# Chunked attention, softplus layer and three-way-maximum layer on one core: two places for x and another split of the softplus

### What is the reference?

```python
def _attn_ref(q, k, v):                       # q, k, v: [8, 8, 576, 64] f32
    B, H, S, D = q.shape
    chunk = 64
    ...
    scores = scale * np.matmul(q_c, k_c.transpose(0, 1, 2, 4, 3))
    scores = scores - np.max(scores, axis=-1, keepdims=True)
    attn = np.exp(scores)
    attn = attn / (np.sum(attn, axis=-1, keepdims=True) + 1e-09)
    out = np.matmul(attn, v_c)
    ...

def _moe_ref(x, w_in, w_out):                 # x [4608, 512], w_in [512, 2048], w_out [2048, 512]
    h = x @ w_in
    g = np.maximum(h, 0.0) + np.log1p(np.exp(-np.abs(h)))
    return (g @ w_out).astype(np.float32)

def _moe2_ref(x, w1, w2, w3, w_out):          # w1, w2, w3 [512, 768], w_out [768, 512]
    h = np.maximum(np.maximum(x @ w1, x @ w2), x @ w3)
    return (h @ w_out).astype(np.float32)

def reference(**kwargs):
    ...
    attn_out = _attn_ref(**attn_kwargs)
    x = np.ascontiguousarray(attn_out.transpose(0, 2, 1, 3)).reshape(B * S, H * D)
    x = _moe_ref(x=x, **moe_kwargs)
    return _moe2_ref(x=x, **moe2_kwargs)
```

### What does the change do?

There are two places for x, `x_hi0`/`x_lo0` and `x_hi1`/`x_lo1`, which the tiles use in turn. ScalarE rounds each quarter from PSUM straight into the free place after its burst (`round_x`), VectorE subtracts it from the same PSUM data at blocks 5, 9, 13 and 15 (`SPLIT_AT`), and `x_next` is gone. A burst waits for `x_split` of the quarter before it, where it waited for `x_staged`. The tile loop on ScalarE and VectorE holds two tiles, so that the place is a constant. In the softplus, ScalarE makes 1 + e (`Identity` with a bias of 1) and takes the logarithm of that; VectorE computes ((1 + e) - 1) - e, subtracts it from the logarithm and adds max(h, 0); with the later `g_lo` subtraction these are four steps. Some second-stage weights wait for `h_ready` of the last tile's first block, not for its `x_split`. Hunks that only rename `x_hi` to `x_hi0` or pass `slot` on are left out.

```diff
@@ -46,9 +46,10 @@
 
 
     BURST_AT = {2: 0, 6: 1, 10: 2, 14: 3}
+    SPLIT_AT = {5: 0, 9: 1, 13: 2, 15: 3}
     TURN_AT = {0: (0, 1), 3: (1, 0), 4: (1, 1), 7: (2, 0), 8: (2, 1), 11: (3, 0), 12: (3, 1)}
     Y_SLOT = [0, 1, 2, 0]
-    assert FB == 16 and KT == 4 and MB * J == 18 and NT >= 4
+    assert FB == 16 and KT == 4 and MB * J == 18 and NT >= 5 and NT % 2 == 1
 
     y_scratch = nc.dram_tensor("y_scratch", (NT - 1, KT, P, TOK), F32, kind="Internal").ap()
 
@@ -79,23 +80,24 @@
         q_sb = sb("q_sb", [P, 2, TOK], into=ph1)
         k_sb = sb("k_sb", [P, 2, TOK], into=ph1)
         v_sb = sb("v_sb", [P, 2, CH // 2, P], into=ph1)
-        x_next = sb("x_next", [P, KT, TOK], into=ph1)
         probs = sb("probs", [P, TOK], into=ph1)
 
 
         probs_t = sb("probs_t", [P, 2, CH // 2, D], into=ph1)
+        x_hi1 = sb("x_hi1", [P, KT, TOK], F32R, into=ph1)
+        x_lo1 = sb("x_lo1", [P, KT, TOK], F32R, into=ph1)
+        expo = sb("expo", [P, 2, TOK], into=ph1)
+        logs = sb("logs", [P, TOK], into=ph1)
+        gsum = sb("gsum", [P, 2, TOK], into=ph1)
+        g_hi = sb("g_hi", [P, 2, TOK], F32R, into=ph1)
+        g_lo = sb("g_lo", [P, 2, TOK], F32R, into=ph1)
         ident = sb("ident", [P, P], into=ph1)
         row_max = sb("row_max", [P, 2, CH], into=ph1)
         row_sum = sb("row_sum", [P, CH], into=ph1)
         row_den = sb("row_den", [P, CH], into=ph1)
         row_inv = sb("row_inv", [P, 2, CH], into=ph1)
-        sb("fill", [P, 4 * TOK - P - 6 * CH], into=ph1)
-        expo = sb("expo", [P, 2, TOK], into=ph1)
-        logs = sb("logs", [P, TOK], into=ph1)
-        gsum = sb("gsum", [P, 2, TOK], into=ph1)
-        g_hi = sb("g_hi", [P, 2, TOK], F32R, into=ph1)
-        g_lo = sb("g_lo", [P, 2, TOK], F32R, into=ph1)
         ph1.close()
+        x_hi, x_lo = [x_hi0, x_hi1], [x_lo0, x_lo1]
 
 
         ph2 = ctx.enter_context(ExitStack())
@@ -180,14 +181,14 @@
         w2_hi = [wx_hi[:, i] for i in range(MB)]
         w2_lo = [wx_lo[:, i] for i in range(MB)]
         for i in range(MB):
-            blocks.append((w_out2[i], w2_hi[i], w2_lo[i], x_split, KT * NT))
+            blocks.append((w_out2[i], w2_hi[i], w2_lo[i], h_ready, FB * (NT - 1) + 1))
         wm_hi, wm_lo = {}, {}
         for u in list(range(IN_SLOTS, MB * J)) + list(range(IN_SLOTS)):
             if u < IN_SLOTS:
                 hi, lo, freed, count = win_hi[:, u], win_lo[:, u], h_ready, FB * (NT - 1) + u + 1
             else:
                 e = MB + u - IN_SLOTS
-                hi, lo, freed, count = wx_hi[:, e], wx_lo[:, e], x_split, KT * NT
+                hi, lo, freed, count = wx_hi[:, e], wx_lo[:, e], h_ready, FB * (NT - 1) + 1
@@ -360,7 +361,7 @@
                 pe.wait_ge(v_loaded[s], 16 * (2 * t + kt // 2 + 1))
                 if not first:
                     pe.wait_ge(probs_turned, 2 * (n - KT + 1))
-                    pe.wait_ge(x_staged, n - KT)
+                    pe.wait_ge(x_split, n)
                 else:
                     for a in range(2):
                         pe.wait_ge(turned_copied[a], n + 1)
@@ -384,7 +385,7 @@
                         pe.wait_ge(x_split, KT * t + kt + 1)
                     w = slice(P * kt, P * kt + P)
                     mm = product(h_ps[f % 2], win_hi[:, f, w], win_lo[:, f, w],
-                                 x_hi[:, kt], x_lo[:, kt], kt == 0, kt == KT - 1)
+                                 x_hi[t % 2][:, kt], x_lo[t % 2][:, kt], kt == 0, kt == KT - 1)
                 mm.then_inc(h_ready, 1)
 
             def output(t, f, first):
@@ -486,20 +487,13 @@
                     nc.scalar.copy(pt[0:D, a], turned_part(ps, a, 0))
                     nc.scalar.copy(pt[D:P, a], turned_part(ps, a, 1)).then_inc(turned_copied[a], 1)
 
-            def stage_x(t, kt, ahead):
+            def round_x(t, kt, slot, ahead):
                 if kt < KT - 1 or ahead:
 
                     act.wait_ge(scores_ready, KT * t + kt + 2)
                 else:
                     act.wait_ge(att_ready, KT * t + kt + 1)
-                act.wait_ge(x_split, KT * (t - 1) + kt + 1)
-                nc.scalar.copy(by_chunk(x_next[:, kt]), attended(att_ps)).then_inc(x_staged, 1)
-
-            def split_x(t):
-                act.wait_ge(h_ready, FB * t)
-                for kt in range(KT):
-                    act.wait_ge(x_staged, KT * (t - 1) + kt + 1)
-                    nc.scalar.copy(x_hi[:, kt], x_next[:, kt]).then_inc(x_hi_done, 1)
+                nc.scalar.copy(by_chunk(x_hi[slot][:, kt]), attended(att_ps)).then_inc(x_hi_done, 1)
 
             def round_g(t, f, first):
                 act.wait_ge(g_done, FB * t + f + 1)
@@ -530,8 +524,12 @@
                     nc.scalar.activation(expo[:, f % 2], expo[:, f % 2], ACT.Exp, scale=-1.0)\
                         .then_inc(expo_done, 1)
                     act.wait_ge(expo_done, n + 1)
-                    nc.scalar.activation(logs[:], expo[:, f % 2], ACT.Ln, bias=1.0)\
-                        .then_inc(logs_done, 1)
+                    if not first or f >= 2:
+                        act.wait_ge(g_split, n - 1)
+                    nc.scalar.activation(gsum[:, f % 2], expo[:, f % 2], ACT.Identity, bias=1.0)\
+                        .then_inc(plus_one, 1)
+                    act.wait_ge(plus_one, n + 1)
+                    nc.scalar.activation(logs[:], gsum[:, f % 2], ACT.Ln).then_inc(logs_done, 1)
                     if not last and f in BURST_AT:
                         kt = BURST_AT[f]
                         if kt < KT - 1:
@@ -541,13 +539,11 @@
                 if not first:
                     act.wait_ge(y_stored[0], 32 * t)
                     act.wait_ge(y_stored[2], 16 * t)
-                if not last:
-                    split_x(t + 1)
 
             def round_x0(kt):
 
                 act.wait_ge(att_ready, kt + 1)
-                nc.scalar.copy(by_chunk(x_hi[:, kt]), attended(att_ps0[kt])).then_inc(x_hi_done, 1)
+                nc.scalar.copy(by_chunk(x_hi0[:, kt]), attended(att_ps0[kt])).then_inc(x_hi_done, 1)
 
             for kt in range(KT - 1):
                 exp_probs(0, kt, probs0[kt])
@@ -624,7 +621,7 @@
                 dve.wait_ge(scores_ready, n + 1)
                 if beside:
 
-                    dve.wait_ge(x_staged, n - KT)
+                    dve.wait_ge(x_hi_done, n)
                 maxima = row_max[:, kt % 2].rearrange("p (a j) -> p a j", a=2)
                 nc.vector.tensor_reduce(maxima, scored(ps), AX_X, ALU.max).then_inc(max_done, 1)
                 dve.wait_ge(max_done, n + 1)
@@ -665,11 +662,11 @@
                         step = nc.vector.transpose(probs_t[to, :, :, q_], src[:, :, :, l])
                 step.then_inc(probs_turned, 1)
 
-            def split_x(t):
-                for kt in range(KT):
-                    dve.wait_ge(x_hi_done, KT * t + kt + 1)
-                    nc.vector.tensor_tensor(x_lo[:, kt], x_next[:, kt], x_hi[:, kt].bitcast(F32),
-                                            ALU.subtract).then_inc(x_split, 1)
+            def split_x(t, kt, slot, ps):
+                dve.wait_ge(x_hi_done, KT * t + kt + 1)
+                nc.vector.tensor_tensor(by_chunk(x_lo[slot][:, kt]), attended(ps),
+                                        by_chunk(x_hi[slot][:, kt].bitcast(F32)),
+                                        ALU.subtract).then_inc(x_split, 1)
 
             def split_g(t, f):
 
@@ -704,21 +701,21 @@
                         turn(t + 1, *TURN_AT[f])
                     if f == FB - 1 and ahead:
                         turn(t + 2, 0, 0)
+                    if not last and f in SPLIT_AT:
+                        split_x(t + 1, SPLIT_AT[f], 1 - slot, att_ps)
                     if scored_next:
                         shift(*scored_next, att_ps, probs[:], True, True)
 
 
-                    dve.wait_ge(expo_done, n + 1)
-                    nc.vector.tensor_scalar(gsum[:, b], expo[:, b], 1.0, 1.0, ALU.add, ALU.subtract)\
-                        .then_inc(rounded, 1)
-                    dve.wait_ge(rounded, n + 1)
+                    dve.wait_ge(plus_one, n + 1)
+                    nc.vector.scalar_tensor_tensor(out=expo[:, b], in0=gsum[:, b], scalar=1.0,
+                                                   in1=expo[:, b], op0=ALU.subtract,
+                                                   op1=ALU.subtract).then_inc(excess_done, 1)
+                    dve.wait_ge(excess_done, n + 1)
                     dve.wait_ge(logs_done, n + 1)
-                    nc.vector.tensor_tensor(gsum[:, b], logs[:], gsum[:, b], ALU.subtract)\
+                    nc.vector.tensor_tensor(gsum[:, b], logs[:], expo[:, b], ALU.subtract)\
                         .then_inc(rest_done, 1)
                     dve.wait_ge(rest_done, n + 1)
-                    nc.vector.tensor_tensor(gsum[:, b], gsum[:, b], expo[:, b], ALU.add)\
-                        .then_inc(log1p_done, 1)
-                    dve.wait_ge(log1p_done, n + 1)
```

(50 more changed lines are left out.)

### Where does the old version spend its time?

One profiled execution on the slowest core, in us unless ns is written; L12 is line 12 of the kernel. 1 busy time (PEld: TensorE's weight loads), 2 busy tenths in 40 slices (PEclk: granted clock), 3 DMA queues, 4 the chain that ended last, 5 costly groups with the idle time before them and its releaser, 6 DMA issues.

```text
span 1482.1 us, 21379 instructions
## 1 busy us (share of the span) xinstructions
PE 1437.3 (97%) x8368; PEld 1177.2 (79%) x8368; DVE 871.6 (59%) x1442; ACT 519.7 (35%) x893; POOL 125.9 (8%) x118
## 2 busy tenths in 40 slices
PE   5898999999999999999999999999999999999999
PEld 4677887878878788787888778888888888888887
DVE  6888888888888888888887872121212122122211
ACT  3344545544454454545444341211212121211211
POOL 6650000000000000000001930000000000000000
PEclk9899999999999999999999999999999999999999
DMA  6330111102021020201101410101010110101000
GB/s 234 96 104 30 65 34 60 43 22 72 22 72 41 24 72 22 72 25 40 58 1 60 110 31 30 57 0 57 0 57 14 42 45 12 57 0 57 14 14 28
DMA packets 38078, 70.14 MB, mean 47 GB/s; under 512 B 4224, under 2 KB 4224, under 8 KB 38016
## 3 DMA queue, kind: packets, MB, share of 16 engines
q1 hardware_dynamic: 38016, 69.22, 14.3%
HBM read 51.38 MB, written 17.83 MB: 47 GB/s over the span
## 4 chain that ended last, share of the span: by engine, by line
PE 78%; DVE 14%; ACT 4%; issue 3%; DMA 1%; DVEq 0%; SPq 0%; ACTq 0%
PE pair L330 26%; PE pair L332 25%; PE pair L331 25%; DVE gsum L719 3%; DVE gsum L716 3%; DVE gsum L722 2%; DVE probs_t L665 2%; DVE gsum L712 1%; ACT g_hi L508 1%; ACT expo L530 1%; PE pair L372 1%; ACT expo L528 1%; PE pair L344 1%; ACT logs L533 1%; DVE row_max L629 1%
## 5 line engine op out<-in xcount | busy, mean ns | idle before, releaser
L330 PE MATMUL pair<-x_hi,win_hi 128*128 128x512 f32 x1152 | 455.9, 396 | 21.0 <-DVE gsum L722 11.2
L331 PE MATMUL pair<-x_hi,win_lo 128*128 128x512 f32 x1152 | 450.7, 391 | 0.0
L332 PE MATMUL pair<-x_lo,win_hi 128*128 128x512 f32 x1152 | 450.5, 391 | 0.0
L330 PEld LDWEIGHTS pair<-x_hi,win_hi 128*128 128x128 f32 x1152 | 217.3, 189 | 74.4 <-DVE gsum L722 26.0
L332 PEld LDWEIGHTS pair<-x_lo,win_hi 128*128 128x128 f32 x1152 | 217.6, 189 | 45.9
L331 PEld LDWEIGHTS pair<-x_hi,win_lo 128*128 128x128 f32 x1152 | 217.4, 189 | 43.9
L508 ACT CAST g_hi<-gsum 128x512 fp32r<-128x512 f32 x144 | 89.3, 620 | 415.6 <-DVE gsum L722 369.3
L330 PE MATMUL pair<-g_hi,wout_hi 128*128 128x512 f32 x576 | 224.6, 390 | 3.0 <-DVE g_lo L677 3.0
L331 PE MATMUL pair<-g_hi,wout_lo 128*128 128x512 f32 x576 | 224.2, 389 | 0.0
L332 PE MATMUL pair<-g_lo,wout_hi 128*128 128x512 f32 x576 | 224.1, 389 | 0.0
L769 DVE TENSOR_TENSOR branch_max<-pair,first_branch 128x512 f32<-128x512 f32 x54 | 37.3, 691 | 294.1 <-PE pair L332 276.7
(11 more groups left out here) (73 smaller groups left out, 1338.7 us busy)
## 6 DMA issues: line engine op xcount, KB each, us to landing
q_sb<-q_dram SPq DMA_DIRECT2D x36, 256.0 KB, 3.3
k_sb<-k_dram SPq DMA_DIRECT2D x36, 256.0 KB, 3.8
v_sb<-v_dram SPq DMA_DIRECT2D x36, 256.0 KB, 3.1
out_dram<-stage SPq DMA_DIRECT2D x36, 256.0 KB, 2.0
y_scratch<-stage SPq DMA_DIRECT2D x32, 256.0 KB, 2.2
y_raw<-y_scratch SPq DMA_DIRECT2D x32, 256.0 KB, 3.3
raw<-w_out_dram SPq DMA_DIRECT2D x22, 256.0 KB, 2.7
raw<-w_max_dram SPq DMA_DIRECT2D x18, 256.0 KB, 2.6
```

The costliest lines, as they stand in the source:

```text
L330: pe.matmul(ps, w_hi, x_hi_, start=start, stop=False)
L331: pe.matmul(ps, w_lo, x_hi_, start=False, stop=False)
L332: return pe.matmul(ps, w_hi, x_lo_, start=False, stop=stop)
```

### How fast was the old version?

| what | value |
|---|---|
| profiled execution: time, span of the profile | 1484.04 us, 1482.1 us |
| busy, PE (TensorE matmul) | 1437.3 us, 97% |
| busy, DVE (VectorE) | 871.6 us, 59% |
| busy, ACT (ScalarE) | 519.7 us, 35% |
| busy, POOL (GpSimd) | 125.9 us, 8% |
| chain that ended last, by engine | PE 78%, DVE 14%, ACT 4%, issue 3%, DMA 1% |
| L716, `logs - gsum` on VectorE, mean of 144 | 741 ns |
| L719, `gsum + expo` on VectorE, mean of 144 | 764 ns |
| L722, `max(h, 0) + gsum` on VectorE, mean of 144 | 691 ns |
| L528, absolute value on ScalarE, mean of 144 | 595 ns |

### Faster or slower?

Change in run time: -1.3%.

The changed kernel takes 1463.78 us, the median of four runs (1462.51 to 1465.49), beside 1483.35 us for the kernel before (four runs). The ratio is 0.9869 with a 95% interval of 0.9852 to 0.9887: 19.6 us less.

The account below looks back on a forecast made before the run. The prediction took TensorE to set the end. From 1483.5 us it took 9.4 us for the boundary waits and 1.3 us for the start-up, giving 1472.8 us; it predicted 1473 us, range 1469 to 1481 us.

Parts of the forecast that it names:

- TensorE sets the end, nearly all loss in the middle sits at the tile boundary: Between 300 and 400 us: TensorE busy 98.77 of 100 us, losing nearly all the rest between two tiles.
- The two places take the x_lo wait off the boundary and save 9.4 us: Tile boundaries: splitting x before the next tile removes seven waits for x_lo, 1.34 us each, 9.4 us in all.
- Less work on VectorE gives 1 to 2 us in the start-up: Start-up tile: VectorE is full, 20.77 of 23 us; less work shortens softplus waits of 11.2 us by 1 to 2 us.
- VectorE's steps: Softplus, per block: a 0.43 us step goes; two subtractions and an addition, about 0.7 us each, become two subtractions.
- The burst has 0.4 us of slack, which is thin: Burst at 312.32 us: the split would end 0.8 us late, but VectorE comes about 1.2 us earlier, leaving 0.4 us.
- The way to the other side: Bursts: ScalarE's longer sequence holds VectorE, some 24 stall 0.8 us each, about 1492 us; chance of slower 0.06.

### Why was the prediction wrong?

The forecast was 1473 us (1469 to 1481), 10.7 us less than before; measured were 1463.78 us, 19.6 us less. The direction was right; the two smaller stretches of the kernel, where GpSimd works, were priced at 1.3 us together and brought more than half of the gain.

**The main cause.** The new softplus makes all of the gain: alone in the kernel before it took 1461.90 us (0.9863, 0.9847 to 0.9880), the whole change 1463.78 us (0.9869, 0.9852 to 0.9887). It shortens VectorE's loop in each block. Where GpSimd splits weights beside VectorE, in the start-up and in the last tile, VectorE's steps that read two operands from SBUF are stretched, and so is its `tensor_scalar`. One loop there took up to 6.40 us (6.18 us on average over seven) against TensorE's 5.43 us per block, and TensorE waited; with the new softplus most turns take about 4.99 us. With GpSimd silent in the last tile, the old softplus takes 78.88 us up to block 15 instead of 83.16, the same as the new one. With GpSimd's weight subtraction left out everywhere, the new softplus wins 9.6 us instead of 20.7. So a little over half of the gain hangs on GpSimd's work, and most of the rest is the boundary between the middle tiles. For the last tile this is shown; in the start-up a part of that half can be TensorE's clock, which was granted in full once GpSimd had less work.

**"TensorE sets the end, nearly all loss in the middle sits at the tile boundary": right.** It works 99.80 instead of 98.77 of 100 us there, and a middle tile takes 92.60 instead of 93.83 us.

**"The two places take the x_lo wait off the boundary and save 9.4 us": about right in size, wrong in its cause.** Of the 9.4 us, 2.0 lay at the first boundary, in the start-up, and 7.4 at the six later ones. From tile 1 on the change won 7.5 us. But with the new softplus alone, and the split of x still at the end of the tile, all seven waits fall to 2.0 us and a middle tile to 92.83 us: it was the late softplus of block 15, ahead of the split on VectorE, that made TensorE wait. With the two places alone the kernel took 1487.37 us, 4.7 us more than before (1.0035, 1.0023 to 1.0048), as the waits only moved to the bursts, 16.0 us at ten of them. Beside the new softplus the places win 0.23 us per middle tile, and no gain of theirs shows in the whole time. That this term came out near its size is luck.

**"Less work on VectorE gives 1 to 2 us in the start-up": the step that failed.** The sum had 1.3 us; the traces show tile 1 begin 8.9 us earlier with the whole change, of which 6.1 us are TensorE's shorter waits for VectorE, and 11.2 us earlier with the new softplus alone. The term had only the step lengths of undisturbed blocks to go by (0.43 and 0.7 us). Beside GpSimd, which was busy for 22.28 of 23 us in the very row that the prediction used, the two dropped steps are longer: making and taking off the 1 (L712) took 1.11 us and `gsum + expo` (L719) 1.66 us in one block of the last tile, and the step that replaces them 0.73 us in the same tile of the changed kernel. The start-up's share isn't exact, since it differs from trace to trace with the same instructions there: tile 1 began at 143.93 and at 141.71 us with the old softplus, at 135.01 and 138.64 us with the whole change. By the medians about 7 us are left for it, still five times the 1.3 us of the sum.

**A term was missing.** The sum had nothing for the last tile, which is 4.3 us shorter, although GpSimd splits weights there too. The three stretches of the traces, 8.9 us for the start-up, 7.5 us for tiles 1 to 7 and 4.3 us for the last, make 20.7 us in the profiled execution; the forecast had 10.7.

**VectorE's steps were miscounted.** The prediction lets a step of 0.43 us go and, besides, turns two subtractions and an addition into two subtractions. With the `g_lo` subtraction counted, three subtractions are left. VectorE has one instruction less per block (1298 instead of 1442 in all, for 144 blocks), and in the quiet middle this is worth the 0.43 us alone. Taken by itself, this error would make the start-up term too large, not too small.

**"The burst has 0.4 us of slack, which is thin": right as a danger, not in size.** The sum was made for a burst at block 14, and there the split is 1.1 us early. At block 6 it is late, and TensorE waits for 0.20 us.

**The way to the other side (the bursts stall if VectorE isn't early, 1492 us)** is what the two places do without the new softplus, 1487.37 us. Its condition, that ScalarE's longer sequence holds VectorE back, did not come true: ScalarE's busy time rose from 47.37 to 58.37 of 100 us, and in tiles 1 to 6 TensorE waits for no more than 0.20 us each.

### What carries over to other kernels?

When the engine at the limit waits at one place for one operation, look at what the producing engine did just before: moving the operation moves the wait, shortening the loop ahead of it removes it. Cost a VectorE step by its rows in each stretch apart; a step of 0.43 us in the quiet middle was one of 1.11 us beside GpSimd, and so dropping it was worth most where the middle's rows don't look. Compare the length of the loop between two engines, waits and all, with the period of the engine that should set the pace: busy shares below 100% don't say that the loop fits. In the last tile VectorE was busy for 64.94 of 83.16 us, and TensorE waited for it.

### What did the runs show of the hardware?

- VectorE steps with two SBUF inputs and the `tensor_scalar` slow down beside GpSimd's cast and subtraction, those with an input from PSUM don't. In the last tile of the kernel before, with GpSimd at work (line, its instructions, min/median/max ns):

```profile
L712 DVE TENSOR_SCALAR gsum<-expo x7: 559/1110/1189, 810.4 to 847.2; 128x512 f32<-128x512 f32 x7
```

```profile
L719 DVE TENSOR_TENSOR gsum<-gsum,expo x7: 982/1661/1666, 812.6 to 849.4; 128x512 f32<-128x512 f32 x7
```

```profile
L722 DVE SCALAR_TENSOR_TENSOR gsum<-pair,gsum x8: 690/692/692, 807.8 to 851.1; 128x512 f32<-128x512 f32 x8
```

  With GpSimd kept silent until the first stage is done, L712 is at 0.43 us and L719 at 0.69 us in the same tile, and so they are from 124 to 786 us of the kernel before, where GpSimd is silent. Transfers don't do this: in the changed kernel the DMA share is 0.63 from 142 to 147 us, and the steps take 0.69 us. With GpSimd's cast alone, L719 has a median of 0.69 us in the last tile. The Trainium skill, page "SBUF — State Buffer", section "Who interferes with whom", says that a VectorE instruction with two SBUF inputs contends with a GpSimd instruction that reads SBUF, and so can a `tensor_scalar` in a mode that uses two ports, while one with at most one SBUF input outside those modes doesn't. These traces agree: 1.66 us against 0.69 us for two SBUF inputs, 1.11 us against 0.43 us for the `tensor_scalar`, 0.69 us in either case for PSUM and SBUF.
- TensorE's granted clock fell in the start-up of the kernel before (0.74 from 37 to 50 us, after 2.79 busy us in the 7 us before), and once more after the pause of 2.0 us at the first tile boundary (PE busy, PE clock, DMA share, GB/s):

```profile
137.00:142.00 5.00, 3.00 (x9) 0.76 0.00 0
142.00:147.00 5.00, 5.00 (x21) 0.90 0.01 3
```

  From 140 to 143 us it was 0.50, the lower level of 1.2 instead of 2.4 GHz, and a product took 0.63 us there and 0.39 us after it. The pause alone does not decide it: the kernel before with GpSimd kept silent in the last tile has the same instructions up to there and the same pause of 2.0 us, and its clock stays at 1.00; the six later pauses of 1.2 us show 1.00 too. This stretch at the lower level explains most of the 2.2 us by which tile 1 began later in the one trace (an estimate: nine distances of about 0.43 us from product to product, where they are 0.23 us after it, make 1.8 us). The kernels in which GpSimd only rounds the weights have 1.00 all through the first 150 us. Why the clock fell there and not here is open, and so is how much of a faster start-up it gives.
